# Each pair's sum and difference moved from GpSimd to VectorE, with copies, weight preparation and statistics in another order

**Profile.** The page is one execution under the profiler, slowest core; times in us unless marked ns, Lnnn a source line. Parts: engine busy times, 40 slices in busy tenths (PEclk is TensorE's granted clock), DMA queues, the critical chain, the costliest instruction groups (busy, mean ns, idle before and its releaser), DMA issues. The chain is left out here.

```text
span 587.1 us, 11982 instructions
## 1 busy us (share of the span) xinstructions
PE 556.1 (95%) x4474; PEld 432.3 (74%) x4474; DVE 431.3 (73%) x690; ACT 305.9 (52%) x580; POOL 276.2 (47%) x264
## 2 busy tenths in 40 slices
PE   9999999999999999999989997979899999999994
PEld 5999887666666566666556666858788888888884
DVE  3556899798858666677884798877979688684547
ACT  1346576556844545453455456637544456444542
POOL 2669972476300042253765246883344645362123
PEclk9999999999999999999999999979999999999998
DMA  7999890000447874635369633314831636536101
GB/s 261 391 383 375 277 298 4 2 19 2 71 99 204 261 172 98 188 102 171 124 185 268 161 106 100 109 54 133 174 135 63 199 89 184 120 113 196 66 2 73
DMA packets 83563, 88.53 MB, mean 151 GB/s; under 512 B 39978, under 2 KB 65714, under 8 KB 82868
## 3 DMA queue, kind: packets, MB, share of 16 engines
q1 hardware_dynamic: 81156, 83.00, 48.2%
q10 hardware_dynamic: 1872, 3.21, 1.5%
q0 software_dynamic: 480, 1.57, 0.9%
HBM read 64.96 MB, written 13.64 MB: 134 GB/s over the span
## 5 line engine op out<-in xcount | busy, mean ns | idle before, releaser
L791 PE MATMUL bank<-arena 128*128 128x256 f16 x2016 | 258.1, 274 | 19.6 <-ACT arena L1276 8.3
L791 PEld LDWEIGHTS bank<-arena 128*128 128x128 f16 x2016 | 196.0, 98 | 75.5 <-ACT arena L1276 9.8
L812 PE MATMUL bank<-arena 128*128 128x512 f16 x576 | 144.1, 379 | 0.7 <-DVE arena L1675 0.4
L890 PE MATMUL bank<-arena 128*128 128x256 f16 x1008 | 126.0, 274 | 0.0
L890 PEld LDWEIGHTS bank<-arena 128*128 128x128 f16 x1008 | 99.1, 98 | 12.2 <-issue 0.3
L812 PEld LDWEIGHTS bank<-arena 128*128 128x128 f16 x576 | 56.0, 98 | 44.1 <-issue 0.8
L1787 DVE TENSOR_TENSOR arena<-arena 128x512 f16<-128x512 f32 (+1 forms) x72 | 65.2, 932 | 8.0 <-ACT arena L1233 8.0
L1233 ACT ACTIVATE arena<-arena 128x512 f16<-128x512 f32 (+1 forms) x96 | 53.4, 572 | 20.2 <-PE bank L890 9.3
L2153 POOL TENSOR_TENSOR arena<-arena 128x256 f32<-128x256 f32 x24 | 23.9, 998 | 72.3 <-ACT arena L1289 33.4
L1156 ACT ACTIVATE arena<-arena 128x512 f16<-128x512 f32 x48 | 30.2, 629 | 45.8 <-DVE arena L1717 43.1
L1667 DVE SCALAR_TENSOR_TENSOR arena<-arena 128x512 f16<-128x512 f32 x48 | 39.4, 821 | 18.6 <-ACT arena L1156 18.6
(11 more groups left out here) (145 smaller groups left out, 830.1 us busy)
## 6 DMA issues: line engine op xcount, KB each, us to landing
arena<-fold_dram SPq DMA_DIRECT2D x24, 896.0 KB, 5.1
arena<-w SPq DMA_DIRECT2D x48, 256.0 KB, 5.6
arena<-w SPq DMA_DIRECT2D x24, 512.0 KB, 6.3
arena<-attn SPq DMA_DIRECT2D x15, 512.0 KB, 6.9
fold_dram<-arena SPq DMA_DIRECT2D x8, 896.0 KB, 4.6
arena<-attn SPq DMA_DIRECT2D x4, 1024.0 KB, 10.5
out<-arena SPq DMA_DIRECT2D x12, 256.0 KB, 6.0
x_near<-arena ACTq DMA_DIRECT2D x6, 256.0 KB, 6.4
```

The source lines that it names most:

```text
L791: last = nc.tensor.matmul(bank_, wst[:, i, wx, w, kt, :], xs[s % 2][:, x, ux, :, kt, :], start=not started and k == 0, stop=k == 5, skip_g ...
L812: last = nc.tensor.matmul(ops[t][:], hT[n % 2][:, half, hx, t * P:(t + 1) * P], wdn[:, i, wx, half * DM:(half + 1) * DM], start=first and ...
L890: last = nc.tensor.matmul(acc[q][:, HT * t:HT * t + HT], block_[:, P * t:P * t + P], wd2[:, m % 4, wx, SHARE_W[q], :], start=i == 0 and t ...
```

**Old kernel.**

- median of 3 runs: 589.4 us (588.49 to 589.53)
- the profiled execution's own time: 588.88 us
- its span: 587.1 us
- TensorE busy: 556.1 us (95%)
- VectorE busy: 431.3 us (73%)
- ScalarE busy: 305.9 us (52%)
- GpSimd busy: 276.2 us (47%)

**Task.**

```python
def _moe_ref(x, w_ch1, w_ch2):            # x: (2, 768, 512)
    X = np.fft.fft(np.fft.fft(x, axis=1), axis=2)
    u = x + np.real(X)
    un = (u - mean(u)) / np.sqrt(var(u) + 1e-06)
    return u + np.maximum(un @ w_ch1, 0.0) @ w_ch2      # 512x2048, 2048x512

def _moe2_ref(x, g_ln, w_ch1, w_ch2):
    xn = (x - mean(x)) / np.sqrt(var(x) + 1e-6) * g_ln
    return x + np.maximum(xn @ w_ch1, 0.0) @ w_ch2
```

**Patch.** GpSimd's middle_parts becomes VectorE's, called between block_lo(n - 1, 3) and the rest of the pair. ScalarE copies the third round before it takes the ReLU of z21, and TensorE's last round waits for three copies in place of four. block_hi(n, 1) moves to the next pair. The weights' preparation moves: the largest values of w3 are found by VectorE alone, one chunk in each of pairs 10 to 17; those of w4 in pairs 8 and 9 by VectorE and ScalarE. Chunks of w4 are split two pairs earlier, those of w3 in pairs 20 to 27 in place of 22 to 29. Statistics, the normalisation, scale_rows and some loads move to other pairs. Cut to its core:

```diff
-TOPS = PAIR + 4
-LARGEST = {8: ((), (), (0,)), 9: ((2,), (4,), (6,)), 10: ((8,), (10,), (12,)), 11: ((14,), (), ())}
-LARGEST_ACT = {8: ((), (), (1,)), 9: ((), (3,), (5,)), 10: ((7,), (9,), (11,)), 11: ((13,), (15,), ())}
-W4_CHUNK = dict(zip(range(13, 21), range(SLOTS)))
-W3_CHUNK = dict(zip(range(22, 30), range(SLOTS)))
+TOPS4, TOPS3 = PAIR + 2, 2 * PAIR + 2
+LARGEST4 = {8: ((), (0,), (2,)), 9: ((), (4,), (6,))}
+LARGEST4_ACT = {8: ((), (1,), (3,)), 9: ((), (5,), (7,))}
+LARGEST3 = dict(zip(range(10, 18), range(SLOTS)))
+W4_CHUNK = dict(zip(range(11, 19), range(SLOTS)))
+W3_CHUNK = {20: (0,), 21: (1,), 22: (2,), 23: (3, 4), 24: (5,), 26: (6,), 27: (7,)}
...
-        sum4, spread4 = [ring[1], ring[0]], part16(96 * KB, 2, 7, HT)
+        sum4, spread4 = ring[0], part16(96 * KB, 2, 7, HT)
...
# TensorE, pair_of_seven
                 shares(n, 2)
-                pe.wait_ge(copy_out, 5 * m + 4)
+                pe.wait_ge(copy_out, 5 * m + 3)
                 product(n, a, S4, B22, True, round_done)
...
# ScalarE, pair_of_seven
                 nc.scalar.activation(c1, both[:], ACT.Copy, scale=H_SCALE2).then_inc(copy_out, 1)
                 if m > 0:
+                    block_hi(n - 1, 1)
                     block_hi(n - 1, 2)
                     block_hi(n - 1, 3)
...
                 nc.scalar.activation(c2, both[:], ACT.Copy, scale=H_SCALE2).then_inc(copy_out, 1)
-                if n in W3_CHUNK:
-                    up_hi(1, W3_CHUNK[n], (0,))
-                act.wait_ge(zq_done, 3 * m + 1)
-                nc.scalar.activation(c2[:, 0:HT], c2[:, 0:HT], ACT.Relu).then_inc(copy_out, 1)
+                for c in W3_CHUNK.get(n, ()):
+                    up_hi(1, c, (0,))
...
                 nc.scalar.activation(zz, both[:], ACT.Copy, scale=H_SCALE2).then_inc(copy_out, 1)
-                if n in W3_CHUNK:
-                    up_hi(1, W3_CHUNK[n], (1,))
+                act.wait_ge(zq_done, 3 * m + 1)
+                nc.scalar.activation(c2[:, 0:HT], c2[:, 0:HT], ACT.Relu).then_inc(copy_out, 1)
+                for c in W3_CHUNK.get(n, ()):
+                    up_hi(1, c, (1,))
...
# VectorE
+            def middle_parts(n):
+
+                m = n - SEVEN
+                dve.wait_ge(copy_out, 5 * m + 2)
+                nc.vector.tensor_tensor(c2[:, 0:HT], c2[:, 0:HT], c2[:, HT:TOK], ALU.add).then_inc(zq_done, 1)
+                nc.vector.tensor_tensor(c1[:, 0:HT], c1[:, 0:HT], c2[:, HT:TOK], ALU.subtract).then_inc(zq_done, 1)
...
                 if m > 0:
                     block_lo(n - 1, 0)
-                    block_lo(n - 1, 1)
+                for c in W3_CHUNK.get(n - 1, ()) if m > 0 else ():
+                    up_lo(1, c, (1,))
...
                 if m > 0:
+                    block_lo(n - 1, 1)
                     block_lo(n - 1, 2)
                     block_lo(n - 1, 3)
+                middle_parts(n)
...
-                    if i == (0 if s == GROUPS else 2):
+                    if i == 3:
                         row_scale(prep)
-                        normalise(prep, range(NT))
+                        normalise(prep, (0, 1))
+                    if i == 4:
+                        normalise(prep, (2, 3))
...
# GpSimd
-                middle_parts(n)
...
                 fourth_sum(n)
-                if s == GROUPS and i < 4:
-                    up_sums(1, 4 + i)
+                if s == GROUPS and i < 2:
+                    up_sums(1, 6 + i)
+                if prep is not None and i in (3, 4):
+                    scale_rows(prep, (2 * i - 6, 2 * i - 5))
```

More of the change, by code:

```diff
@@ L330, in tiles2, with turns, scales @@
             return v.rearrange("p (t n) -> p t n", t=2)
+        def turns(hi):
+            return {3: 4, 5: 3}.get(hi, hi)
+        def scales(hi):
+            return {3: 5, 5: 4}.get(hi, hi)
         def flips(s, n):
@@ L446, in _, with load_w3_early @@
             sp.wait_ge(wl_done[1], SLOTS)
[L447 to L454, removed]
+            for c in range(SLOTS):
+                if c >= 4:
+                    sp.wait_ge((large_done, mag_done[2])[c % 2], (c - 4) // 2 + 1)
+                load_down(sp, 1, c, ring[c % 4], wmax_in[c % 4])
+            def load_w3_early(c):
+                if c > 0:
+                    sp.wait_ge(wred, 3 + c)
+                load_up(sp, 1, c, raw_max, w3max_in)
             def load_w3(c):
-                if c < 3:
-                    sp.wait_ge(wl_done[3], (7, 7, 8)[c])
+                if c == 1:
+                    sp.wait_ge(wred, 3 + SLOTS)
+                elif c < 3:
+                    sp.wait_ge(wl_done[3], SLOTS - 1 + c // 2)
                 else:
@@ L498, in send_rows @@
                     sp.dma_start(out[t], U[:, t, :]).then_inc(y_out, 16)
-            sp.wait_ge(mag_done[2], SLOTS)
+            sp.wait_ge(mag_done[2], SLOTS // 2)
+            load_w3_early(0)
             load_w4(0)
             load_w4(1)
-            for k in range(5):
-                flip(2, k)
+            load_w3_early(1)
+            load_w3_early(2)
             for c in range(SLOTS - 1):
+                for k in {0: (0,), 1: (1, 2), 2: (3, 4), 3: (5, 6)}.get(c, ()):
+                    flip(2, k)
                 send_w4(c)
@@ L508, in _ @@
                     load_w4(c + 2)
-                if c == 0:
-                    for k in (5, 6):
-                        flip(2, k)
+                if c + 3 < SLOTS:
+                    load_w3_early(c + 3)
+            load_w3(1)
             load_w3(0)
[L513 to L516, removed]
             send_w4(SLOTS - 1)
             load_w3(2)
+            load_fold(0)
+            for k in (0, 1, 2):
+                flip(GROUPS, k)
             load_fold(1)
-            for k in (3, 4, 5):
+            load_w3(3)
+            for k in (3, 4):
                 flip(GROUPS, k)
-            load_w3(3)
-            flip(GROUPS, 6)
+            load_w3(4)
+            for k in (5, 6):
+                flip(GROUPS, k)
             load_fold(2)
+            load_w3(5)
             load_fold(3)
-            load_w3(4)
-            load_w3(5)
             load_w3(6)
+            load_w3(7)
             load_fold(4)
-            load_w3(7)
             for n in range(SEVEN + 3, PAIR * STAGES):
@@ L851, in pair @@
                 product(n, seventh[:, 0:HT], A22, T4, True, p4_done)
+                if n == TOPS4:
+                    spread_rows(3, 5)
+                if n == TOPS3:
+                    spread_rows(2, 3)
                 if before:
@@ L864, in pair @@
                     down(n - 1, 0, 1)
+                if n == TOPS4:
+                    spread_back(3, 5)
+                if n == TOPS3:
+                    spread_back(2, 3)
                 pe.wait_ge(z22_out, n + 1)
@@ L1179, in pair @@
                     q_rows(4)
-                for j in LARGEST_ACT.get(n, ((),) * 3)[0]:
-                    largest_magnitude(j)
+                for c in LARGEST4_ACT.get(n, ((),) * 3)[0]:
+                    largest_magnitude(c)
                 if prep is not None:
-                    if i == late + 2 and s > 0:
+                    if (s, i) in ((1, 2), (2, 1)):
                         deviation(prep)
@@ L1210, in pair @@
                     down_hi(i)
-                for j in LARGEST_ACT.get(n, ((),) * 3)[1]:
-                    largest_magnitude(j)
+                for c in LARGEST4_ACT.get(n, ((),) * 3)[1]:
+                    largest_magnitude(c)
                 act.wait_ge(p3_done, n + 1)
@@ L1219, in pair @@
                     normal(1, (2, 3))
-                for j in LARGEST_ACT.get(n, ((),) * 3)[2]:
-                    largest_magnitude(j)
+                for c in LARGEST4_ACT.get(n, ((),) * 3)[2]:
+                    largest_magnitude(c)
             def block_hi(n, g):
@@ L1265, in pair_of_seven @@
                 nc.scalar.activation(c2, both[:], ACT.Copy, scale=H_SCALE2).then_inc(copy_out, 1)
-                if n in W3_CHUNK:
-                    up_hi(1, W3_CHUNK[n], (0,))
-                act.wait_ge(zq_done, 3 * m + 1)
-                nc.scalar.activation(c2[:, 0:HT], c2[:, 0:HT], ACT.Relu).then_inc(copy_out, 1)
+                for c in W3_CHUNK.get(n, ()):
+                    up_hi(1, c, (0,))
+                if prep is not None and i == 2:
+                    deviation(prep)
                 if prep is not None:
@@ L1423, in largest_of_all @@
                     dve.wait_ge(wred, 3)
-                if m > 1:
-                    dve.wait_ge(large_done, SLOTS // 2 * (m - 1))
-                    dve.wait_ge(mag_done[2], SLOTS // 2 * (m - 1))
+                if m == 2:
+                    dve.wait_ge(wred, 3 + SLOTS)
+                if m == 3:
+                    dve.wait_ge(large_done, SLOTS // 2)
+                    dve.wait_ge(mag_done[2], SLOTS // 2)
                 nc.vector.tensor_reduce(wmax[:, m:m + 1], wmax_chunks[:, m, :], AX.X, ALU.max).then_inc(wmax_done, 1)
@@ L1459, in walls @@
             def walls(lo, hi, frm=spare):
```

(98 more changed lines are left out.)

62 lines of the change are left out of this document (29 added, 33 removed).

**Forecast.** TensorE was taken to bound the kernel, with GpSimd's queue delaying the third copy in the second MLP. 589.4 - 8.3 (waits) - 2.7 (clock dip) + 1.0 (crowding, transfers) = 579.4 us, between 574.5 and 586.0 us.

**Effect.** Run time went down by 3.6%.

The kernel after took 568.0 us (median of 4 runs, 565.96 to 569.38) where the kernel before took 589.3 us: a ratio of 0.9638, with a 95% interval from 0.9605 to 0.9671. The profiled execution took 568.72 us, its span is 566.9 us.

The account below looks back on a forecast made before the run.

Parts of the forecast that it names:

- the term for the moved preparation work: Last pairs of the first MLP: 1 us given back for crowding there and for transfers whose order changes.
- more than pays: Early second-MLP pairs: moving three of six weight chunks ahead outweighs VectorE's two added operations, about 0.84 us per pair.
- its 11.0 us: Second MLP: the forecast gain, 8.3 us of TensorE's waits and 2.7 us of clock dip.
- TensorE waits for the third copy, which stands behind a ReLU that needs GpSimd's sum.: Second MLP: GpSimd's queue sets the third copy; such waits of TensorE come to 8.3 us in four places.
- Take both causes away, and all 8.3 us come off.: Second MLP: third copy ahead of the ReLU and sums on VectorE remove all 8.3 us from TensorE's path.
- has room in most pairs, but not in an early one (10.97 of 11): VectorE, second MLP: 8.09 of 11 us busy in most pairs, 10.97 of 11 in an early one.
- the 1 us of loss: Amount given back for crowding in the last first-MLP pairs and for transfers whose order changes.
- put VectorE behind: Pairs 20 to 23: each stalls TensorE about 3 us, plus a 2.7 us dip; about 593 us, slower at 0.08.
- The dip of the clock, 2.7 us: Behind the longest wait: granted clock 0.69 over 11 us costs about 2.7 us and should go with the wait.
- Sums on VectorE cost 0.84 us a pair.: Second MLP: two operations of 256 columns at 0.42 us each, 20 us in 24 pairs on VectorE.

**Why the prediction was wrong.**

The direction was right, and the size was not: 10.0 us were forecast, and 21.3 us came, from 589.3 to 568.0 us. The step that failed is the term for the moved preparation work. The prediction put the weights' timetable, the extra reductions and the other order of transfers together at a loss of 1 us, and said only that the chunks' move "more than pays" in the early pairs. That timetable, with the statistics of the first MLP's pairs, is the main cause of the gain: with it alone, and everything inside the second MLP's pairs as before, the kernel took 576.6 us, 12.7 us less.

The part that the prediction did price, the third copy ahead of the ReLU and the sums on VectorE, came out near its 11.0 us. Put into the kernel before without the timetable, these two edits gave 582.7 us, a ratio of 0.9849, which is 8.9 us of 589.3 with an interval from 5.8 to 12.0. The two shares, 12.7 and 8.9 us, add up to 21.6 us, near the 21.3 of the whole change. In the other direction the order inside the pairs, put on top of the timetable with the sums still on GpSimd, took 576.6 to 569.4 us (7 us by the medians, 9 by the ratios; this order holds a few more moves than the two edits).

Why the two edits alone stop short was tested directly. In the kernel before with both of them, the low parts of six weight chunks were left out on VectorE alone, and the time fell to 572.4 us, a ratio of 0.9704: VectorE's load in the first pairs of the second MLP was the limit of that kernel.

Point by point:

- **"TensorE waits for the third copy, which stands behind a ReLU that needs GpSimd's sum."** The chain was read rightly: in pair 28 GpSimd was held 3.46 us by scale_rows, ScalarE idled 5.22 us, TensorE 4.14 us. What held GpSimd was read in part only: ahead of scale_rows stood four sums of a weight chunk, 4.3 us. With the timetable alone they are gone, scale_rows takes 3.39 us as before, the copy still stands behind the ReLU, and the pair takes 9.44 us in place of 16.20; all waits for the third copy fell from 8.3 to 2.1 us. So most of the waits that the prediction gave to the order go with the timetable as well.
- **"Take both causes away, and all 8.3 us come off."** Not as stated. With the copy moved ahead of the ReLU alone the time fell only to a ratio of 0.9935, and TensorE waited 6.6 us in the same four pairs for the fourth copy, which stood behind the same ReLU. With the sums on VectorE alone the ratio was 0.9913, and the waits sat at VectorE's list. With both, in one profiled execution 5 us longer than the median, TensorE still waited 6.8 us in pairs 24 to 29, 5.7 us of it for first copies, and these pairs were only 4.1 us shorter than the 67.7 us before. A chain of waits names the last link; behind it stood a second engine that was nearly as late.
- **VectorE "has room in most pairs, but not in an early one (10.97 of 11)".** The row was seen and used only inside the 1 us of loss. With both edits in the kernel before it was the second limit: VectorE was busy 62.33 of 63.60 us over these six pairs. In the kernel after it is busy 52.48 of 55.00 us there.
- **The pairs outside 24 to 29.** The sum had no term for them except the 1 us of loss. They gave 10.5 us: 4.7 us before pair 24, and 5.8 us behind pair 29. The second were in the same list of waits, as 3.3 us for transfers into the token buffers and 0.8 us of a first copy, and were taken to stay. They went without any change to the list of transfers: with the timetable alone pairs 30 to 47 took 162.7 us, and with the new order inside the pairs on top, the sums still on GpSimd, 155.9 us. Which move of the order heals them (the copy, the blocks' parts, the normalised rows in two pairs) was not separated. That they are an echo of VectorE's overload in pairs 24 to 29 is not shown: they were also missing with the sums on VectorE alone (158.5 us), where VectorE was as full.
- **The four more reductions and five chunks in pairs 20 to 23 "put VectorE behind" and cost time.** They did not. In the 60 us up to 340 us, which hold these pairs, VectorE's busy time rose from 42.82 to 46.78 us and TensorE's from 55.89 to 59.99 us. The 4.7 us before pair 24 come with the timetable (5.1 us with the timetable alone, none with the two edits of the order), and they vary: with the same timetable, and the sums of the second MLP on GpSimd, the profiled execution was only 2.0 us shorter there. Whether the earlier chunks, the other reductions or the statistics bring them was not tried separately.
- **The dip of the clock, 2.7 us, "should go with the wait".** It did. The granted clock in pair 28 was 0.69 over 11 us before (1.2 GHz for part of it), and it is 1.00 over the whole of the second MLP's pairs after (334.6 to 554 us). The prediction's wait and dip in that pair, 6.8 us, agree with the 7.0 us by which the step to pair 29 was over 9.17 us. It goes with the timetable alone too, where the clock is 1.00 over pairs 24 to 29.
- **Sums on VectorE cost 0.84 us a pair.** They took 11.7 and 10.0 us in 24 pairs, 0.90 us a pair, so the size was right; but their place did not matter in the end. The kernel after with the sums put back on GpSimd took 569.4 us, a ratio of 0.9631 against 0.9638. The Trainium skill, "Perfetto Trace Analysis", section "Optimizing Scalar/DVE Operations", says that moving work between GpSimd and VectorE might not help because they share a port to SBUF. The outcome of these two runs agrees with it, and they do not test the reason. In the kernel before, where GpSimd's list was the late one, the same move alone brought a ratio of 0.9913.

**What to carry to other kernels.**

Before a chain of waits is priced, look in the same stretch for the engine that would be late next, by its busy share there and not over the span: an engine that is busy 10.97 of 11 us is a second cause, and taking the first away moves the wait to the next copy. When a stage is overloaded for a few pairs only, moving preparation out of them can be worth more than changing who does the stage's own work. Look at everything that stands ahead of the late operation in its engine's list, not only at the last piece: here four weight sums of 4.3 us stood before the 3.46 us that were named. Waits for transfers need not be a matter of bandwidth: here they went when only the order of the engines' work changed. And before stretches of two traces are compared, check how far each profiled execution lies from its kernel's median.

**What the runs showed of the hardware.**

One of VectorE's operations with two inputs in SBUF took 3.6 times as long while GpSimd worked. In the kernel before with both edits of the order, the same difference of 256 columns, once with GpSimd idle and once beside GpSimd's operations on 512 columns, of which the first is shown:

```profile
355.60 0.41 DVE L1794 TENSOR_TENSOR arena<-arena 128x256 f32<-128x256 f32 x1
...
385.75 1.45 POOL L2040 TENSOR_TENSOR arena<-arena 128x512 f32<-128x512 f32 x1
...
386.00 1.49 DVE L1794 TENSOR_TENSOR arena<-arena 128x256 f32<-128x256 f32 x1
```

It took 0.41 us alone and 1.49 us beside GpSimd, for the same work. GpSimd's operation ended at 387.20 us and VectorE's at 387.49 us, 0.29 us behind it. The Trainium skill, "SBUF — State Buffer", section "SBUF: two separate sides", describes such a stall: the port pair that the two engines share is a lock held for a whole instruction, so that the loser waits and does not run at half speed. The trace agrees with that in this pair of rows.

It does not follow that a lighter GpSimd makes VectorE faster overall. VectorE's 48 low parts of 512 columns took 1,039 ns each in the kernel before, and 1,046 ns with the sums moved to VectorE there, though GpSimd's busy time fell from 276 to 239 us; VectorE became 18 us busier. With the timetable alone they took 1,052 ns. Only with the new order inside the pairs did they fall, to 907 ns with the sums on GpSimd, whose busy time was 277 us, and to 870 ns in the kernel after. That is part of why VectorE is only 6.3 us busier in the end. So it was the order of the work that came with shorter operations, and not the amount on GpSimd; that fewer of them ran beside one of GpSimd's is a guess that no run tests.
